# Order of the first loads, and eight more early products in the routing of an attention + expert kernel

### What is the reference?

```python
# 1. attention with a delta rule: batch 4, 8 heads, 768 steps, head size 48
k_n = k / (norm(k) + 1e-6)
for t in range(S):
    y[:, :, t] = q_t @ state
    state += beta_t * outer(k_t, v_t - k_t @ state)

# 2. x = y as (3072, 384); 8 experts, w1[e] (384, 1024), w2[e] (1024, 384)
logits = x @ w_gate;  P = exp(logits - logits.max())
for _ in range(8):                      # the "routing", on the whole matrix
    P /= P.sum(1, keepdims=True) + 1e-9
    P /= P.sum(0, keepdims=True) + 1e-9
    P *= N / E
for e in range(E):
    out += P[:, e:e+1] * (np.maximum(x @ w1[e], 0) @ w2[e])

# 3. h = x @ w_in (384, 2048);  y = (h * sigmoid(1.702 h)) @ w_out
```

### Which lines change?

Eight more early groups (halves 1 and 2 for block 1), so 124 in all and 31 units. The routing's 29 groups are laid out as 7 before the exponential, two in each of the 8 rounds, and six after the transposes of the routing matrix. ScalarE issues the stores of these six on its own queue. The load of the first half of `w2` is issued after the round trip of the routing matrix and after the first three weight loads. At the start the order of loads is `kv` 0, identity, `beta`, `kq` 0 (both streams), masks, and the gate and the first halves of `w1` come some steps later; the one semaphore for the constants becomes three, and each engine waits for what it uses where it first uses it. The number of products stays the same.

```diff
-    return alone + both + [(0, (1,))]
+    return alone + both + [(1, (1,)), (2, (1,)), (0, (1,))]
...
-        def early_store(sp, n):
+        def early_store(eng, n):
             _, hn, blk, f = EARLY_OF[n]
-            sp.wait_ge(act_e, n + 1)
-            sp.dma_start(h_early[hn, blk, f, :, :], h_out[:, n % RING, :]).then_inc(st_h[n % RING], 16)
+            eng.wait_ge(act_e, n + 1)
+            eng.dma_start(h_early[hn, blk, f, :, :], h_out[:, n % RING, :]).then_inc(st_h[n % RING], 16)
...
                     load_kv(0)
-                    sp.dma_start(beta_t[:, :, :], beta_cols[:, :, :]).then_inc(ld_const, 16)
-                    sp.dma_start(mask[:, :, :], masks[:, :, :]).then_inc(ld_const, 16)
-                    sp.dma_start(ident[:, :], masks[:, IDENT, :]).then_inc(ld_const, 16)
-                    sp.dma_start(gate_raw[:, :, :], w_gate.rearrange("(k p) e -> p k e", p=P)).then_inc(ld_gate, 16)
-
-                    early_w1_load(sp, 0)
-                    early_w1_load(sp, 1)
+                    sp.dma_start(ident[:, :], masks[:, IDENT, :]).then_inc(ld_ident, 16)
+                    sp.dma_start(beta_t[:, :, :], beta_cols[:, :, :]).then_inc(ld_beta, 16)
+                    load_kq(0, 0)
+                    load_kq(0, 1)
+                    sp.dma_start(mask[:, :, :], masks[:, :, :]).then_inc(ld_mask, 16)
...
                         store(p, 4)
+                        if p == -1:
+                            sp.dma_start(gate_raw[:, :, :], w_gate.rearrange("(k p) e -> p k e", p=P)
+                                         ).then_inc(ld_gate, 16)
+                            early_w1_load(sp, 0)
+                            early_w1_load(sp, 1)
...
-                    pe.wait_ge(ld_const, 48)
-                    pe.wait_ge(pool_pad, 2)
                     for p in BODIES:
+                        if p == -1:
+                            pe.wait_ge(ld_ident, 16)
+                            pe.wait_ge(pool_pad, 2)
                         body(p)
...
-                    dve.wait_ge(ld_const, 48)
...
                     for p in BODIES:
+                        if p == -2:
+                            dve.wait_ge(ld_mask, 16)
...
                         pool.wait_ge(dve_inv, 2 * p + 2)
+                        pool.wait_ge(ld_beta, 16)
...
-        AFTER_EXP = list(ROUTING)
-        LEFT = len(AFTER_EXP)
-
-        def in_sinkhorn(n):
-
-            return AFTER_EXP[LEFT * n // SINKHORN:LEFT * (n + 1) // SINKHORN]
+        IN_SINKHORN = [[next(ROUTING) for _ in range(2)] for _ in range(SINKHORN)]
+        AFTER_ROUTING = list(ROUTING)
...
-                for n in range(IN_ATTENTION, EARLY):
+                for n in range(IN_ATTENTION, AFTER_ROUTING[0]):
                     early_store(sp, n)
...
-                load_w2(0)
 
                 sp.wait_ge(act_rows, 2)
...
                 sp.wait_ge(st_r, 32)
                 sp.wait_ge(pool_w1e, KC * len(PASSES))
+                for s in range(RING):
+                    load_weight(s)
+                load_w2(0)
...
+                for n in AFTER_ROUTING:
+                    early(n)
                 up(0)
...
+                for n in AFTER_ROUTING:
+                    early(n)
+                    early_store(act, n)
```

More of the change, by code:

```diff
@@ L165, in build @@
         h_early = nc.dram_tensor("h_early", (E * NH, 2, FC, P, TB), F32, kind="Internal").ap()
-        ld_const, ld_gate = sem("ld_const"), sem("ld_gate")
+        ld_beta, ld_mask, ld_ident, ld_gate = map(sem, ("ld_beta", "ld_mask", "ld_ident", "ld_gate"))
         ld_kv = [sem(f"ld_kv{s}") for s in range(NSLOT)]
@@ L401, in _ @@
                         store(p, 3)
-                        if pair(p + 3) is not None:
+                        if p > -3 and pair(p + 3) is not None:
                             load_kq(p + 3, 0)
-                        if pair(p + 3) is not None:
+                        if p > -3 and pair(p + 3) is not None:
                             load_kq(p + 3, 1)
                         store(p, 4)
+                        if p == -1:
[3 more added lines that the diff above has]
+                            early_w1_load(sp, 1)
                         if p == EARLY_FROM - 1:
@@ L1064, in _ @@
                     pool.memset(state.rearrange("p a n w m d -> p (a n w m d)"), 0.0).then_inc(pool_pad, 1)
-                    pool.wait_ge(ld_const, 48)
+                    pool.wait_ge(ld_ident, 16)
                     pool.tensor_copy(ident16[:, :], ident[:, :]).then_inc(pool_pad, 1)
                     for p in BODIES:
+                        if p == -2:
+                            pool.wait_ge(ld_mask, 16)
                         body(p)
@@ L1192, in _ @@
                         early_w1_load(sp, i)
-                    if n == AFTER_EXP[0]:
+                    if n == IN_SINKHORN[0][0]:
                         load_h(LOADED[0])
-                load_w2(0)
                 sp.wait_ge(act_rows, 2)
@@ L1202, in _ @@
                 sp.wait_ge(pool_w1e, KC * len(PASSES))
+                for s in range(RING):
+                    load_weight(s)
+                load_w2(0)
                 for s in range(FFN0 * NB):
                     hn, k = s // NB, s % NB
-                    load_weight(s)
+                    if s >= RING:
+                        load_weight(s)
                     if k == 1:
@@ L1393, in _ @@
                               start=True, stop=True).then_inc(pe_sink, 1)
-                    for m in in_sinkhorn(n):
+                    for m in IN_SINKHORN[n]:
                         early(m)
@@ L1446, in _ @@
                 early(BEFORE_EXP[2])
-                for n in AFTER_EXP:
-                    early(n)
+                for pair_of in IN_SINKHORN:
+                    for n in pair_of:
+                        early(n)
                 for n, rows in enumerate(SPLIT_ROWS):
```

### Where does the old version spend its time?

How to read it: one execution, slowest core, us unless ns; L and a number is a source line. 1 busy time by engine, 2 the same in 40 slices (tenths; PEclk the granted TensorE clock), 3 DMA queues, 4 the chain that set the end, 5 groups by cost and what they waited for, 6 DMA issues and landing times.

```text
span 2384.8 us, 35935 instructions
## 1 busy us (share of the span) xinstructions
PE 2342.4 (98%) x14643; PEld 1939.5 (81%) x14643; DVE 1020.1 (43%) x2003; ACT 641.9 (27%) x1207; POOL 1168.4 (49%) x1043
## 2 busy tenths in 40 slices
PE   5999999999999999999999999999999999999999
PEld 4888888888778888888888888888888888888887
DVE  5977676664433333333343333333433432322222
ACT  3444444444321111111111111111111223223222
POOL 4555454442165454454555555455545575444432
PEclk9999999999999999999999999999999999999999
DMA  3133333232322121221221222122211210000001
GB/s 105 58 117 125 109 113 112 98 114 90 125 77 64 50 50 36 56 71 60 50 83 51 65 66 84 49 49 84 80 51 51 83 41 14 27 14 14 14 23 58
DMA packets 124916, 159.95 MB, mean 67 GB/s; under 512 B 6672, under 2 KB 72656, under 8 KB 124752
## 3 DMA queue, kind: packets, MB, share of 16 engines
q1 hardware_dynamic: 124752, 157.65, 21.5%
HBM read 122.40 MB, written 35.23 MB: 66 GB/s over the span
## 4 chain that ended last, share of the span: by engine, by line
PE 74%; DMA 0%; DVE 0%; ACT 0%; issue 0%; SPq 0%; DVEq 0%
PE bank L1385 41%; PE bank L1370 31%; PE bank L210 2%; DMA w_raw<-route_dram 0%; DMA route_dram<-x_sum 0%; PE bank L1307 0%; PE bank L1392 0%; PE bank L1299 0%; ACT L1444 0%; ACT h_out L220 0%; DVE route L1561 0%; DVE rowsum L1555 0%; DVE rowsum L1559 0%; DVE route L1573 0%; DVE colsum L1565 0%
## 5 line engine op out<-in xcount | busy, mean ns | idle before, releaser
L1260 POOL TENSOR_TENSOR h_hl<-h_out,h_hl 128x512 fp32r<-128x512 f32 x480 | 617.8, 1294 | 832.2 <-ACT h_hl L1461 832.2
L1385 PE MATMUL bank<-h_hl,w_hl 128*128 128x512 f32 x4320 | 994.1, 389 | 0.4 <-issue 0.4
L1385 PEld LDWEIGHTS bank<-h_hl,w_hl 128*128 128x128 f32 x4320 | 810.8, 188 | 169.0 <-issue 0.7
L1461 ACT CAST h_hl<-h_out 128x512 fp32r<-128x512 f32 x480 | 296.3, 620 | 1100.4 <-DVE h_out L1522 1081.6
L1370 PE MATMUL bank<-x_early,w_hl 128*128 128x512 f32 x1836 | 427.2, 391 | 5.6 <-DVE h_out L1522 5.1
L1370 PEld LDWEIGHTS bank<-x_early,w_hl 128*128 128x128 f32 x1836 | 346.3, 189 | 78.4 <-DVE h_out L1522 5.5
L1522 DVE SCALAR_TENSOR_TENSOR h_out<-bank,w_raw 128x512 f32<-128x512 f32 x268 | 185.3, 692 | 374.0 <-PE bank L1370 348.7
L1370 PE MATMUL bank<-x_late,w_hl 128*128 128x512 f32 x1440 | 332.9, 389 | 0.0
L1370 PEld LDWEIGHTS bank<-x_late,w_hl 128*128 128x128 f32 x1440 | 270.3, 188 | 56.1
L1543 DVE TENSOR_TENSOR x_sum<-x_sum,bank 128x512 f32<-128x512 f32 x216 | 146.9, 686 | 348.7 <-PE bank L1385 348.7
L210 PE MATMUL bank<-x_early,w_hl 128*128 128x512 f32 x1044 | 281.6, 406 | 0.0
(11 more groups left out here) (118 smaller groups left out, 1709.4 us busy)
## 6 DMA issues: line engine op xcount, KB each, us to landing
w_raw<-in_moe_w SPq DMA_DIRECT2D x48, 768.0 KB, 5.2
h_early<-h_out SPq DMA_DIRECT2D x116, 256.0 KB, 2.0
h_raw<-h_early SPq DMA_DIRECT2D x29, 1024.0 KB, 5.4
w_raw<-route_dram SPq DMA_DIRECT2D x96, 256.0 KB, 4.9
kq_t<-in_kq_rows SPq DMA_DIRECT2D x48, 256.0 KB, 2.8
kv<-in_kv_cols SPq DMA_DIRECT2D x24, 384.0 KB, 3.3
w_raw<-in_moe_w_in SPq DMA_DIRECT2D x4, 768.0 KB, 4.4
w_raw<-in_moe_w_out SPq DMA_DIRECT2D x4, 768.0 KB, 5.0
```

Of the source, the lines that this page charges most:

```text
L1260: pool.tensor_tensor(h_hl[:, s % 2, 1, f, :], gated[:, n % 2, :], h_hl[:, s % 2, 0, f, :].bitcast(F32), ALU.subtract).then_inc(pool_lo, 1)
L1385: m = pe.matmul(bank[:, 4 + kc, :], w2_hl[hn % 2][:, a, f, kc * P:(kc + 1) * P], h_hl[:, s % 2, c, f, :], start=n + f == 0, stop=n == len( ...
L1461: act.copy(h_hl[:, s % 2, 0, f, :], gated[:, n % 2, :]).then_inc(act_h, 1)
```

### What were the times without the change?

| what | value |
|---|---|
| time, median of 3 runs | 2387.91 us (2385.45 to 2389.16) |
| the profiled execution | 2386.57 us, span 2384.8 us |
| TensorE products busy | 2342.4 us (98%), 14643 instructions |
| TensorE weight loads busy | 1939.5 us (81%) |
| GpSimd busy | 1168.4 us (49%) |
| VectorE busy | 1020.1 us (43%) |
| ScalarE busy | 641.9 us (27%) |

### What happened to the run time?

The edit hardly moved the run time (-0.18%).

| kernel | time, us | ratio to the kernel before, 95% interval |
|---|---|---|
| before, 12 runs beside it | 2386.99 (2385.45 to 2389.16) | 1 |
| after, 12 runs | 2382.18 (2381.08 to 2385.08) | 0.9982 (0.9974 to 0.9990) |

The change gives 4.8 us; 14 us were forecast. The profiled execution after has a span of 2380.9 us, against 2384.8.

What follows compares the result with a forecast made beforehand. TensorE, busy 2342.4 of 2384.8 us, was taken to set the end, so only idle and slow stretches could be won: 5.8 + 7.6 + 2.3 - 1.5 = 14 us, giving 2373.5 us, range 2368 to 2380.

Steps and rivals of the forecast that it cites:

- 5.8 us for the start: Kernel start: key rows and identity loaded first bring the first VectorE product to 9.5 to 10 us, gain passed on whole.
- 7.6 for the wait and the slow clock after the transposes: After the routing's transposes: six groups put ahead cover the routing weights' round trip, removing TensorE's 5.08 us wait and slow clock.
- 2.3 in the rounds: Routing rounds: two groups in every round fill TensorE's waits for VectorE, winning 2.3 us.
- 1.5 for w2 loaded later: After the round trip: w2's first half comes near 17 us after the transposes, costing 1 to 2 us of waiting.
- strongest way to the other side: After routing, w2 and stores crowd, w2 10 us later, TensorE idles, clock falls, start gains nothing: about 2393 us; slower 0.02.

### Why was the prediction wrong?

The forecast was 14 us in four terms: 5.8 us for the start, 7.6 for the wait and the slow clock after the transposes, 2.3 in the rounds, less 1.5 for w2 loaded later. Measured were 4.8 us.

**The start was right.** With the new order of loads alone, and everything else as before, the kernel took 2379.45 us against 2386.06: 6.6 us. VectorE's first product came at 9.36 us instead of 15.84, and TensorE met the routing's exponential 6.4 us earlier, so the whole gain was passed on, as assumed. Two details were not as told: eight transfers, not five, stood ahead of the key rows, and the first VectorE product was set by these rows (TensorE waited for them until 7.13 us) and not by GpSimd's chain, which was done by 8.50.

**The step that failed is "20 us of work stand over a round trip of 13: wait and slow clock go, 7.6 us".** It set TensorE's work against one wait, that for the routing weights, and forgot that the six groups laid over it need something of the same transfer engines: each relu reuses one of three buffers, which is free only when an earlier store has landed. The sum has no term for this; before the change such a store landed in 2.0 us (median). Here the stores shared the stretch with the three loads of routing weights. Two of the stores took over 12 us. ScalarE waited 8.2 us for the first of these two and 2.1 us more for the second. TensorE, which needs the relu of all six groups, waited 8.1 us for ScalarE, and the clock fell during that wait, so the next 72 products took 19.1 us; they take 16.6 us where that wait is short. The wait of 5.1 us was filled and one of 8.1 us was made. The routing's part of the change therefore lost 1.8 to 2.7 us (against the start alone, with and without each one's own kernel before) instead of winning 8.4.

**The main cause is how the routing matrix lies in memory.** Every load of weights reads four pieces of 512 B, 4 KB apart, 128 times over, and so runs at 85 to 94 GB/s; three of them, issued together, hold up the stores. With the matrix stored by expert first, so that the four pieces adjoin, and the order of transfers unchanged, the kernel takes 2373.17 us instead of 2382.18. TensorE's wait falls from 8.1 to 1.8 us and the 72 products behind it from 19.1 to 16.6 us, which is the whole difference. Three loads of the same size from an input showed which property counts, with the rest of the change as it was:

| the first three weight loads read | time, us | TensorE's wait behind the six groups, us | mean GB/s of all transfers, 654 to 660 us |
|---|---|---|---|
| the routing matrix, 4 x 512 B, 4 KB apart, repeated | 2382.18 | 8.1 | 81 |
| an input, 4 x 512 B, 4 KB apart, repeated | 2381.85 | 8.9 | 64 |
| an input, 4 x 512 B, 2 KB apart, repeated | 2376.43 | 3.4 | 217 |
| an input, 512 pieces of 512 B, none repeated | 2374.87 | 2.0 | 320 |
| an input, 128 pieces of 2 KB, none repeated | 2374.59 | 2.6 | 260 |
| the routing matrix by expert, one piece of 2 KB, repeated | 2373.17 | 1.8 | 328 |

Number, size and repetition of the pieces are the same in the second and the third row; only the distance differs, and with it the stretch that they span, and 5.4 us go with it. The last row alone couldn't tell distance from size. What in the memory makes that distance bad is not shown.

**The queue was no help and no harm.** With the six stores issued by SyncE instead the kernel took 2382.72 us, against 2382.18. The Trainium skill, "DMA: Bandwidth & Descriptors", section "Issuing engines are not separate DMA queues", says that transfers run on the same 16 engines whichever engine starts them; the two times agree with that. The same page, section "Queues, rings and completion order", has each engine go round between the queues with work, packet by packet. By that rule the stores would have kept moving among the small pieces, and the trace doesn't show it: from 654 to 660 us ScalarE's queue moved 1 packet and SyncE's 975, which kept the engines busy for 45% of the time. Where the stores were held is open.

**The cost of w2 was under-sized.** 1.5 us were allowed, on the assumption that w2 lands 17 us after the transposes; it landed after 21.2 us. With five buffers instead of three, so that the stores hold nobody up, the kernel still took 2376.99 us, and 2372.60 with w2 also issued 5 us before the write of the matrix: 4.4 us. In the change as it was this cost lies hidden in the longer wait in front of it, and w2 early alone moved the time only to 2381.04 us. The prediction's strongest way to the other side (w2, the stores and the weight loads crowd each other) named the true neighbours, but as a remote case at 2393 us, with w2 as the one whose lateness counts and TensorE idle at the first downward product; TensorE stood still earlier, before the first upward one, for the stores.

**The 2.3 us in the rounds came to nothing.** Half of it (1.1 us) was won, and a new wait of 1.1 us took its place: the load of stored groups, 1 MB, now goes out 0.7 us behind a load of w1, stores wait for both, and so does ScalarE. With that load issued two rounds later, the wait is gone from the profile.

**The forecast sum is to be had.** With two weight loads held back until the stores have landed, w2 early and that load moved, the kernel takes 2372.25 us, and 2371.72 us with the matrix by expert first: 14.0 us under the kernel before beside it. So TensorE's new order of work could give what was forecast; the transfers beneath it were not counted.

### What carries over to other kernels?

When work is laid over a wait, list what that work asks of the shared resources, and time its transfers by the company they will have, not by their median elsewhere: here a 256 KB store took 2 us with little beside it and over 12 us beside three weight loads. Look at the rate of small repeated loads as well as at their number; once the first three no longer met the stores, faster weight loads for all 96 units won nothing that shows (2371.72 us against 2372.25); they stood in the way only when three of them met something urgent. And a ring of buffers decides how soon a late store becomes a wait of the main engine: with two buffers more and w2 out of the way, stores that still took 10 us cost nothing that shows (2372.60 us).

### What did the hardware show that was not expected?

Reading four pieces of 512 B over and over into 128 partitions went at 64 to 94 GB/s when the pieces lay 4 KB apart (64 and 81 GB/s as means of 6 us, 85 to 94 in most slices of a load alone). When they lay 2 KB apart, SyncE's queue moved 0.15 MB in the microsecond from 653 us on; with 512 distinct pieces of the same size it moved 0.26 MB in that microsecond. The slow rate held for an input as for an internal tensor, and in the internal one for a load alone as for three in a row: over the stretch from 700 to 1500 us such a load took 4.8 us to land (median), and 3.2 us with the four pieces adjoining.

The Trainium skill, "DMA: Bandwidth & Descriptors", section "Latency and other measured facts", tells of HBM rows that lie large powers of two apart and are slow to copy, clearly so from 2 MiB to 8 MiB. Our 4 KB is far below the distances it names, and no run here joins the two.

TensorE's granted clock fell from 1.00 to 0.50 (1.2 GHz) during the wait of 8.1 us (660.8 to 668.9) and was back at 1.00 from 675 us on. The stretches of the trace after (start:end, length, busy time of each engine and instructions, granted clock, share and rate of transfers):

```profile
660.00:665.00 5.00, 0.77 (x4) 0.31 (x2) 0.00 (x0) 0.00 (x0) 0.00 (x0) 0.90 0.49 153
665.00:670.00 5.00, 1.09 (x3) 0.93 (x4) 0.00 (x0) 1.19 (x2) 0.68 (x1) 0.50 0.76 286
670.00:675.00 5.00, 5.00 (x15) 3.91 (x14) 0.69 (x1) 0.62 (x1) 4.92 (x2) 0.57 0.06 24
675.00:680.00 5.00, 5.00 (x24) 4.14 (x23) 1.52 (x3) 1.24 (x2) 3.92 (x4) 1.00 0.44 161
```

Read down the counts: 15 products in 5 us at 0.57, 24 at 1.00. With the wait at 0.8 us the clock stays at 1.00 throughout, and the 72 products take 16.6 us. Short waits differ too: behind the 1.8 us of the run with the matrix by expert the clock stayed at 1.00 and the 72 products took 16.6 us; behind the 2.0 us of the run with 512 distinct pieces it was 0.77 from 660 to 665 and 0.89 from 665 to 670, and they took 18.2 us. So part of the distance between those two times (2373.17 and 2374.87) is the clock's and not the transfers'.
